# Expert products on one core: x and h turned by transposing DMAs instead of by TensorE

### What does this kernel compute?

```python
def _moe_ref(x, w_gate, w_output_gate, w1, w2):   # x 4608 x 512, w1 8 x 512 x 1024, w2 8 x 1024 x 512
    ...
    e_idx = np.argmax(logits, axis=1)
    ...
    for e in range(E):
        mask = e_idx == e
        ...
        h = np.maximum(x[mask] @ w1[e], 0.0)
        ye = h @ w2[e]
        out[mask] = gate_w[mask, None] * eom[mask, e, None] * ye
    return out

def reference(**kwargs):
    attn_out = _attn_ref(...)
    x = attn_out.transpose(0, 2, 1, 3).reshape(B * S, H * D)
    x = _moe_ref(x=x, ...)
    return _moe2_ref(x=x, ...)   # h = x @ w_in; (h * sigmoid(h)) @ w_out
```

### What was edited?

The turning on TensorE and the two copies out of PSUM go. ACT issues a DMA with `transpose=True` for h of tile m - 1 and one for x of tile m + 1 at the head of step m, SBUF to SBUF, 128 x 2048 and 128 x 1024 values of 16 bits. In `xT` and `hT` the high half's blocks now stand ahead of the low half's. The second product, and with it the scaling of y and its scatter, is done one step earlier: in step m for tile m - 1.

```diff
-    ps_x = psum("ps_xe", [P, KC * 2 * P], F16)
     ps_h = psum("ps_he", [P, 2, 2, 512])
-    ps_t = psum("ps_te", [P, FC * 2 * P], F16)
...
 TensorE, step m
                 pe.wait_ge(t.wsplit_done, need)
-                pe.wait_ge(xT_ready, m + 1)
+                pe.wait_ge(xT_in[u], 16 * (i + 1))
...
-            if past is None and alive(m, u, past, 1):
-                n = m + 1
-                pe.wait_ge(xlow_done, n + 1)
-                wait(pe, xT_ready, n)
-                for c in range(KC):
-                    for h in range(2):
-                        to = (2 * c + h) * P
-                        mm = m_.transpose(ps_x[:, to:to + P], x16[:, h, c * P:(c + 1) * P], t.ident16[:])
-                mm.then_inc(xT_ps, 1)
             if alive(m, u, past, -1):
                 n = m - 1
-                pe.wait_ge(hlow_done, n + 1)
-                wait(pe, hT_ready, n)
-                for c in range(FC):
-                    for h in range(2):
-                        to = (2 * c + h) * P
-                        mm = m_.transpose(ps_t[:, to:to + P], h16[:, h, c * P:(c + 1) * P], t.ident16[:])
-                mm.then_inc(hT_ps, 1)
-            if alive(m, u, past, -2):
-                n = m - 2
                 pe.wait_ge(t.wsplit_done, need2 + 1)
-                pe.wait_ge(hT_ready, n + 1)
+                pe.wait_ge(hT_in, 16 * (n + 1))
                 wait(pe, y_ready, n)
...
 ACT, step m
-            if alive(m, u, past, -2):
-                n = m - 2
-                act.wait_ge(hT_ps, n + 1)
+            if alive(m, u, past, -1):
+                n = m - 1
+                act.wait_ge(hlow_done, n + 1)
                 wait(act, y_ps, n + 1)
-                a.copy(hT[:].bitcast(F32), ps_t[:].bitcast(F32)).then_inc(hT_ready, 1)
+                act.sem_inc(passed, 1)
+                act.dma_start(hT[:].rearrange("p (c s) -> p c s", s=P), h16[:].rearrange("p a f -> p (a f)"),
+                              transpose=True).then_inc(hT_in, 16)
+            if past is None and alive(m, u, past, 1):
+                act.wait_ge(xlow_done, m + 2)
+                wait(act, h_ps, 2 * m)
+                act.sem_inc(passed, 1)
+                act.dma_start(xT[1 - u][:].rearrange("p (c s) -> p c s", s=P), x16[:].rearrange("p a n -> p (a n)"),
+                              transpose=True).then_inc(xT_in[1 - u], 16)
...
-            if past is None and alive(m, u, past, 1):
-                act.wait_ge(xT_ps, m + 2)
-                wait(act, h_ps, 2 * m)
-                a.copy(xT[1 - u][:].bitcast(F32), ps_x[:].bitcast(F32)).then_inc(xT_ready, 1)
             if past is None and alive(m, u, past, 0):
                 act.wait_ge(h_ready, 2 * m + 2)
-                wait(act, hT_ps, m)
+                wait(act, hT_in, 16 * m)
                 a.copy(h16[:, 0, :], h_sb[:]).then_inc(hhigh_done, 1)
             if past is None and alive(m, u, past, 2):
                 n = m + 2
                 act.wait_ge(xscale_done, n + 1)
-                wait(act, xT_ps, n)
+                wait(act, xT_in[1 - u], 16 * (i + 1 + u))
```

More of the change, by code:

```diff
@@ L1059, in experts @@
     x16 = sb("x16", [P, 2, DM], F16)
-    xT = [sb(f"xT_e{u}", [P, KC * 2 * P], F16) for u in range(2)]
+    xT = [sb(f"xT_e{u}", [P, 2 * KC * P], F16) for u in range(2)]
     h_sb = sb("h_sb", [P, F])
@@ L1075, in experts @@
     xlow_done = sem("e_xlow_done")
-    xT_ps = sem("e_xT_ps")
-    xT_ready = sem("e_xT_ready")
+    xT_in = [sem(f"e_xT_in{u}") for u in range(2)]
     h_ps = sem("e_h_ps")
@@ L1081, in experts @@
     hlow_done = sem("e_hlow_done")
-    hT_ps = sem("e_hT_ps")
-    hT_ready = sem("e_hT_ready")
+    hT_in = sem("e_hT_in")
     y_ps = sem("e_y_ps")
@@ L1151, in step @@
             m = 2 * i + u
-            n = m - 3
-            if alive(m, u, past, -3):
+            n = m - 2
+            if alive(m, u, past, -2):
                 wait(pool, y_out, 16 * n)
@@ L1189, in step @@
                 need = pe.value_load(t.halves_needed[0:1, bass.ds(m, 1)], min_val=1, max_val=2 * E)
-            if alive(m, u, past, -2):
-                at2 = pe.value_load(t.slot_at[0:1, bass.ds(m - 2, 1)], min_val=0, max_val=(SLOTS - 1) * SLOT_LEN)
-                need2 = pe.value_load(t.halves_needed[0:1, bass.ds(m - 2, 1)], min_val=1, max_val=2 * E)
+            if alive(m, u, past, -1):
+                at2 = pe.value_load(t.slot_at[0:1, bass.ds(m - 1, 1)], min_val=0, max_val=(SLOTS - 1) * SLOT_LEN)
+                need2 = pe.value_load(t.halves_needed[0:1, bass.ds(m - 1, 1)], min_val=1, max_val=2 * E)
             if past is None and alive(m, u, past, 0):
                 pe.wait_ge(t.wsplit_done, need)
-                pe.wait_ge(xT_ready, m + 1)
+                pe.wait_ge(xT_in[u], 16 * (i + 1))
                 wait(pe, h_ready, 2 * (m - 1))
@@ L1199, in step @@
                         for wh, xh in ((0, 0), (0, 1), (1, 0)):
-                            mm = m_.matmul(ps_h[:, u, half, :], xT[u][:, (2 * c + xh) * P:(2 * c + xh + 1) * P],
+                            mm = m_.matmul(ps_h[:, u, half, :], xT[u][:, (xh * KC + c) * P:(xh * KC + c + 1) * P],
                                            t.w1_16[:, bass.ds(at + (wh * W_LEN + c * F + half * 512), 512)],
@@ L1228, in step @@
                     for wh, hh in ((0, 0), (0, 1), (1, 0)):
-                        mm = m_.matmul(ps_y[:, :], hT[:, (2 * c + hh) * P:(2 * c + hh + 1) * P],
+                        mm = m_.matmul(ps_y[:, :], hT[:, (hh * FC + c) * P:(hh * FC + c + 1) * P],
                                        t.w2_16[:, bass.ds(at2 + (wh * W_LEN + c * DM), 512)],
```

### What does the profiler show before the change?

One profiled execution on the slowest core, in us unless ns is written; L12 is line 12 of the kernel. 1 busy time (PEld: TensorE's weight loads), 2 busy tenths in 40 slices (PEclk: granted clock), 3 DMA queues, 4 the chain that ended last, 5 costly groups with the idle time before them and its releaser, 6 DMA issues. The chain is left out here.

```text
span 1667.8 us, 26761 instructions
## 1 busy us (share of the span) xinstructions
PE 1478.1 (89%) x8252; PEld 798.6 (48%) x8253; DVE 806.3 (48%) x1376; ACT 590.8 (35%) x869; POOL 250.5 (15%) x349
## 2 busy tenths in 40 slices
PE   4877757628998989999995999999999999999998
PEld 3766656514454444455542444444444444444443
DVE  3765748567757777533333333333333333434323
ACT  2433433515535454534332323232323232323222
POOL 6635442331211111211110000000000000000000
PEclk9978777659999999999997999999999999999999
DMA  9453652252413333111111000000000000100000
GB/s 281 117 190 89 225 161 82 70 184 90 160 69 138 138 138 138 51 44 44 45 44 64 26 26 26 26 25 25 25 25 25 22 28 9 41 0 25 0 26 26
DMA packets 55561, 123.90 MB, mean 74 GB/s; under 512 B 4432, under 2 KB 20816, under 8 KB 53200
## 3 DMA queue, kind: packets, MB, share of 16 engines
q1 hardware_dynamic: 45904, 91.55, 16.7%
q0 software_dynamic: 9600, 31.63, 5.4%
HBM read 91.35 MB, written 31.81 MB: 74 GB/s over the span
## 5 line engine op out<-in xcount | busy, mean ns | idle before, releaser
L1494 PE MATMUL ps_o<-wo,act 128*128 128x512 f16 x1728 | 396.5, 379 | 0.9 <-DVE act L1623 0.9
L1481 PE MATMUL ps_hf<-yT,wi 128*128 (+1 forms) x1728 | 397.3, 380 | 0.0
L1618 DVE SCALAR_TENSOR_TENSOR act_f<-ps_hf,unit,sig 128x512 f32<-128x512 f32 x144 | 108.1, 751 | 378.0 <-ACT sig L1542 377.4
L1494 PEld LDWEIGHTS ps_o<-wo,act 128*128 128x128 f16 x1728 | 168.7, 98 | 205.5 <-DVE act L1623 1.9
L1481 PEld LDWEIGHTS ps_hf<-yT,wi 128*128 128x128 f16 x1728 | 167.9, 98 | 196.9 <-issue 0.8
L1200 PE MATMUL ps_he<-w,xT_e 128*128 x960 | 225.8, 395 | 24.9 <-ACT xT_e L1275 14.7
L1542 ACT ACTIVATE sig<-ps_hf,h_scale 128x512 f32<-128x512 f32 x144 | 99.0, 687 | 382.5 <-PE ps_hf L1481 382.5
L1229 PE MATMUL ps_ye<-w,hT_e 128*128 x960 | 213.7, 379 | 1.3 <-ACT hT_e L1247 1.3
L1200 PEld LDWEIGHTS ps_he<-w,xT_e 128*128 128x128 f16 x960 | 95.6, 101 | 149.8 <-issue 48.3
L1623 DVE TENSOR_TENSOR act<-act_f,act 128x512 f16<-128x512 f32 x144 | 99.7, 693 | 106.8 <-ACT act L1553 106.8
L660 PE MATMUL ps_x<-w 128*128 128x162 f32 (+4 forms) x480 | 104.9, 394 | 50.0 <-ACT w L748 49.4
(11 more groups left out here) (227 smaller groups left out, 1363.5 us busy)
## 6 DMA issues: line engine op xcount, KB each, us to landing
raw<-in_moe_w SPq DMA_DIRECT2D x16, 2048.0 KB, 8.0
x_sb<-x_sorted POOLq DMA_DIRECT2D x44, 258.0 KB, 3.0
raw<-in_k SPq DMA_DIRECT2D x12, 768.0 KB, 8.1
raw<-in_v SPq DMA_DIRECT2D x12, 768.0 KB, 10.3
y_in<-y_rows SPq DMA_DIRECT2D x9, 1024.0 KB, 4.9
out<-o_sb SPq DMA_DIRECT2D x9, 1024.0 KB, 3.9
w<-in_q SPq DMA_DIRECT2D x8, 640.0 KB, 8.1
w<-in_q SPq DMA_DIRECT2D x8, 512.0 KB, 8.4
```

The source lines that it names most:

```text
L1481: mm = m.matmul(ps_h[:, f % 2, :], t.wi16[:, wh, c, f * P:(f + 1) * P], yT[:, par, (2 * c + yh) * GROUP:(2 * c + yh + 1) * GROUP] if isins ...
L1494: mm = m.matmul(ps_o[:, j, :], act16[ah][f % 2][:, j * P:(j + 1) * P], t.wo16[:, wh, f, :], start=(f == 0 and ah + wh == 0), stop=(f == FC ...
L1618: v.scalar_tensor_tensor(act_f[f % 2][:], ps_h[:, f % 2, :], unit[:, b:b + 1], sig[f % 2][:], ALU.mult, ALU.mult).then_inc(act_done, 1)
```

### How long did it take before?

| | |
|---|---|
| median of 3 runs | 1667.67 us (1666.39 to 1668.48) |
| profiled execution, own time | 1669.67 us |
| its span in the profile | 1667.8 us |
| mean granted TensorE clock | 0.938 of full speed |
| TensorE busy | 1478.1 us, 89% of the span |
| VectorE (DVE) busy | 806.3 us, 48% |
| ScalarE (ACT) busy | 590.8 us, 35% |
| first products of the experts, L1200 | 960 matmuls, 225.8 us busy |
| second products of the experts, L1229 | 960 matmuls, 213.7 us busy |

### What was predicted before the run?

The prediction took TensorE as the limit, with the transfer through the single hT buffer replacing the turning: 1.9 us more a tile, 76 us over 40 tiles, counted as 60 us, gives 1728 us, between 1622 and 1910 us.

### Did it help?

Change in run time: +7.2%.

| kernel | median us | ratio to before, 95% interval |
|---|---|---|
| before | 1667.03 (1664.77 to 1668.48, 4 runs) | |
| after | 1784.51 (1779.0 to 1790.83, 4 runs) | 1.0723 [1.0699, 1.0747] |

What follows compares the result with a forecast made beforehand.

Steps and rivals of the forecast that it cites:

- TensorE is the limit, and turning is worth 1.34 us a tile: Steady stretch: TensorE works 11.70 us a tile without a gap; removing the turning saves at most 54 us over 40 tiles.
- One hT buffer and a lag of one tile make a tile 5.18 us plus the larger of 5.18 us and the transpose's latency: Second product: hT refills only after the previous tile's second product reads it, and is needed one first product later.
- break-even at 6.5 us: Latency of the h transfer at which a tile takes the same 11.70 us as before the change.
- The h transpose lands in 8.4 us: Transfer of h into hT: 6.2 us for its 512 KB in pieces, and 2.2 us fixed.
- half of a 2 KB packet's 97 ns for each 256-byte piece: Assumed price of the h transpose on the DMA engines: 2048 pieces, 128 per engine, 6.2 us in all.
- the 13.6 us a tile and the 76 us over 40 tiles: Expert tile loop: a tile with the 8.4 us transpose takes 1.9 us more than now, before any allowance for idling.
- the tiles that split weights already idle and take less of it, so I count 60 us: Tiles with weight splitting: their idle time absorbs part of the 76 us, leaving a loss of 60 us.
- The forecast of slower: Whole kernel: the change makes it slower, chance 0.57, against 0.38 for faster and 0.05 for the same.
- the prediction's own formula: Time of a tile: the second product, 5.18 us, plus the larger of 5.18 us and the transfer's whole latency.

### Why was the prediction right in direction and put the loss in the wrong place?

The measured cause: in the 25 steps that also split weights, the transposing DMAs lengthened ACT's stream and came too late for the products. These steps went from 328.0 to 436.5 us, +108.5 us, against +117.5 us for the whole kernel. A transpose by DMA takes 5 to 6 us from issue to landing where TensorE took 1.34 us for x and h together, and up to 13.8 us with the 2 MB weight loads whole. About half of the loss lies in ACT: from one splitting of weights to the next of the same expert it took 10.3 us before and 18.6 us after, 52.5 us over the seven experts. The rest lies in the steps between those rounds, 57.8 us (both counted from the first splitting to the last). With the weight loads cut to a sixteenth the changed kernel was 53 us faster (1784.5 to 1731.3). With the transposes issued from SP instead of ACT, and the second product two tiles behind again with two hT buffers, it was 59 us faster (1725.1). With all three edits it took 1681.8 us, 103 us less. Of these, 78.7 us lie in the weight stage, of its 108.5 us; 14.5 us lie in the steps without weight work and are the saving that the change was made for.

Point by point:

- *TensorE is the limit, and turning is worth 1.34 us a tile.* Right in the steps without weight work. Once the lag was two tiles again, such a step took 10.36 us instead of 11.70, and 12 of them 124.7 instead of 140.7 us. In the weight stage it wasn't so even before: its 25 steps took 35.5 us more than 25 x 11.70 us.
- *One hT buffer and a lag of one tile make a tile 5.18 us plus the larger of 5.18 us and the transpose's latency; break-even at 6.5 us.* Right in form in the steps without weight work. With 6.47 us from issue to TensorE's start a step took 12.39 us, where the formula gives 11.65: 0.26 us ahead of the issue, 0.31 us behind the second product and 0.17 us in that product are not in it. The steps that hid the transpose took 10.37 us, all 12 of them 11.6 us on average against 11.70.
- *The h transpose lands in 8.4 us, half of a 2 KB packet's 97 ns for each 256-byte piece.* Too much. The pieces were as assumed (251 bytes a packet on average), but 23.7 ns each, a quarter. Issue to landing, in the kernel with the second product two tiles behind, was 4.3 us at best and 6.0 us in the median. So the 13.6 us a tile and the 76 us over 40 tiles were wrong: undisturbed tiles cost nothing.
- *"the tiles that split weights already idle and take less of it, so I count 60 us"*. This step failed, and it carried the sum: these tiles took nearly all of the loss. They had idle time on TensorE, but none in the round of ACT and DVE. In one such round ACT came from one splitting to the next in 10.3 us before, in 18.6 us after beside a load, in 15.6 us after without one. Of the 5.3 us that remain without loads, 1.95 and 1.69 us are the two issues; behind them stand 2.0 us to the next splitting in which the profile shows no wait.
- *The load beside the transpose.* The prediction had no term for it. A transpose issued 2.9 us after a 2 MB load held ACT's queue for 5.43 us and freed TensorE after 11.0 us; in the same place with the load cut it was 1.95 and 6.3 us. The Trainium skill, DMA: Bandwidth & Descriptors, section Issuing engines are not separate DMA queues, says that DMAs of all issuing engines run on the same 16 DMA engines and interleave. The runs agree: with the transposes moved to SP's queue and the loads to ACT's, an x transpose beside a load still freed TensorE only 12.2 us after its issue. The section of the Trainium skill adds that the time to initiate a DMA is usually small relative to the DMA itself; here the issue of a transpose took 1.3 to 7.1 us, against 5 to 6 us in the median from issue to landing.

The forecast of slower came true, then, and its 60 us were half of the measured size, by two errors of opposite sign: a latency too long for the quiet tiles, and no collision and no serial round for the busy ones. The direction was luck: with the 6.0 us that a transpose takes, the prediction's own formula gives 11.2 us a tile, less than the 11.70 us before, and the loss came by a way that it had no term for.

What stays open: with all three edits the weight stage is still 29.8 us above the kernel before. ACT's way from one splitting to the next alone is 23 us longer over the seven experts. In the first of them it needs 4.4 us from its half of x to the next splitting, against 0.8 us before, with only the issue of a weight load in it, which in these kernels ACT carries; no run puts that issue elsewhere, so how much of this belongs to the experiment is not shown. Two buffers for the 16-bit halves, tried with the loads whole, gave 6.6 us of the stage, not clear of noise. ACT's issue and the lag gave 37 and 43 us alone and 59 together. They act in different places: moving the issue to SP shortened ACT's seven rounds from splitting to splitting by 31.5 us and nothing between them, the lag of two tiles the stretches between them by 27 us and no round, the cut of the loads both, by 16 and 35 us.

### What carries over to other kernels?

Before work is moved from an engine to the DMA queues, look at the stage where other DMAs run and where another engine than the one relieved sets the pace: idle time on TensorE is no slack for ACT and DVE. A transfer that takes the place of an on-chip copy needs a lag that covers its latency beside the heaviest transfer in the stage (up to 13.8 us here), not its shortest (4.3 us). And the issue of a transposing DMA in a compute engine's stream is an instruction with a length: its waits and its 1.3 to 7 us stop all that stands behind it.

### What did the runs show of the hardware?

- Issuing a transpose of 128 x 2048 16-bit values occupied ACT's queue for 1.34 to 5.99 us (median 1.69), one of 128 x 1024 for 1.25 to 7.14 us (median 1.87); with the weight loads cut to a sixteenth, at most 2.01 and 2.91 us. The issue of a plain 2 MB load took 0.37 us on SP.
- The transposes moved 31.73 MB in 10.5% of 1782.3 us of all 16 engines, 187 us: 170 GB/s while they ran. The Trainium skill, Advanced Engine Details and Errata, section X-Bar Transpose (TRN2), expects them as fast as regular DMAs, 350 to 400 GB/s. This trace doesn't agree: the same share gives q1 (91.55 MB in 16.0%, 285 us) 321 GB/s.
- The median landing of the 258 KB gather rose from 3.0 to 4.8 us with the transposes about, with the weight loads cut to a sixteenth (4.7 us) as well.
